# Attention ahead of a chain of matmuls: down-sampled transposes in a bank of their scores, their copies first on ScalarE, and one identity matmul per unit

### Which function is being tuned?

```python
# q, k, v: batch 2, heads 8, positions 576, width 64
q_d, k_d, v_d = (t.reshape(B, H, S // 4, 4, D).mean(axis=3) for t in (q, k, v))
out_d = sm_attn(q_d, k_d, v_d)                 # softmax(q k^T / 8) v
out_local = sm_attn(q, k, v)                   # scores masked to |i - j| < 4
x = tokens(np.repeat(out_d, 4, axis=2) + out_local)          # 1152 x 512
g = x @ w_gate
y = g * sigmoid(g) * (x @ w_val) @ w_out       # 512 -> 1536 -> 512
P = sinkhorn(exp(y @ route), 8)                # 1152 x 8
out = sum(P[:, e:e+1] * (maximum(y @ w1[e], 0) @ w2[e]) for e in range(8))   # 512 -> 1024 -> 512
```

### Which lines change?

Down-sampled transposes go to banks 1 and 2 of their unit, the second scores bank and T_BANK, in place of T_BANK and O_BANK. The scores of the unit after next then wait until those transposes are copied out, and two other waits go: the one of the transposes for the normalisation of the unit two before, and the one of a unit's result transposes for the copy of the transposes of the unit two behind it. On ScalarE the copy of a down-sampled unit's transposes goes ahead of the next unit's exponentials. KEEP rises from 0 to 1, so each unit from 2 to 26 gets one identity matmul of 512 bf16 columns into its T_BANK ahead of its transposes (the loop over KEEP was there before).

```diff
-        KEEP = 0
+        KEEP = 1
...
                 if UNITS[u][1] == "local":
                     src, dst = ps[0:k, bank(u) + T_BANK, 0:HALF * n], pt[0:k, u % 2, 0:HALF * n]
                 else:
-                    src = ps[0:n, bank(u) + T_BANK:bank(u) + O_BANK + 1, 0:HALF * n]
+                    src = ps[0:n, bank(u) + T_BANK - 1:bank(u) + T_BANK + 1, 0:HALF * n]
                     dst = pt[0:n, u % 2, :].rearrange("p (c m) -> p c m", c=QC)
                 nc.scalar.copy(dst, src).then_inc(pt_ready, 1)
...
             for s in steps:
+                copy_first = is_unit(s - T_LAG) and UNITS[s - T_LAG][1] == "down"
+                if copy_first:
+                    copy_transposed(s - T_LAG)
                 if is_unit(s):
                     exponentials(s)
-                if is_unit(s - T_LAG):
+                if is_unit(s - T_LAG) and not copy_first:
                     copy_transposed(s - T_LAG)
...
                 dst = scores(u)
                 if u >= 2:
                     pe.wait_ge(e_ready, u - 1)
+                    if UNITS[u - 2][1] == "down":
+                        pe.wait_ge(pt_ready, u - 1)
...
                 else:
-                    if u >= 2:
-                        pe.wait_ge(xo_ready, u - 1)
                     for kc in range(QC):
                         for m in range(HALF):
-                            last = nc.tensor.transpose(ps[0:n, bank(u) + T_BANK + kc, m * n:(m + 1) * n],
+                            last = nc.tensor.transpose(ps[0:n, bank(u) + T_BANK - 1 + kc, m * n:(m + 1) * n],
                                                        e_t[0:n, u % 2, m, kc * SDC:(kc + 1) * SDC],
                                                        ident[0:n, 0:n])
...
             def unit_result(u):
                 n, _ = shape(u)
                 pe.wait_ge(xo_ready, u + 1)
-                if is_unit(u + 2) and UNITS[u + 2][1] == "down":
-                    pe.wait_ge(pt_ready, u + 3)
```

### Where does the old version spend its time?

The page is one execution under the profiler, slowest core; times in us unless marked ns, Lnnn a source line. Parts: engine busy times, 40 slices in busy tenths (PEclk is TensorE's granted clock), DMA queues, the critical chain, the costliest instruction groups (busy, mean ns, idle before and its releaser), DMA issues.

```text
span 1070.2 us, 17820 instructions
## 1 busy us (share of the span) xinstructions
PE 1050.7 (98%) x6830; PEld 964.1 (90%) x6830; DVE 616.6 (58%) x1055; ACT 428.8 (40%) x783; POOL 28.0 (3%) x43
## 2 busy tenths in 40 slices
PE   9788999999999999999999999999999999999998
PEld 6677999999999889988998998899899889989987
DVE  7778778864676575553644555364455536445532
ACT  6675444444564323431532343153234315323421
POOL 5500000000000000000000000000000000000000
PEclk9999999999999999999999999999999999999999
DMA  9600011122212101300210120021012002101011
GB/s 289 173 2 21 22 59 40 46 74 79 79 61 99 40 21 40 100 21 1 89 48 20 39 98 20 0 90 47 20 39 98 20 0 91 47 20 39 20 39 49
DMA packets 17619, 58.77 MB, mean 55 GB/s; under 512 B 2076, under 2 KB 2076, under 8 KB 17288
## 3 DMA queue, kind: packets, MB, share of 16 engines
q1 hardware_dynamic: 17432, 57.59, 16.8%
q10 hardware_dynamic: 144, 0.59, 0.2%
HBM read 55.81 MB, written 2.36 MB: 54 GB/s over the span
## 4 chain that ended last, share of the span: by engine, by line
PE 94%; DVE 4%; ACT 1%; issue 1%; ACTq 0%; DVEq 0%
PE ps L1590 45%; PE ps L1466 44%; PE ps L1539 1%; PE ps L1492 1%; PE ps L1509 1%; DVE nm L892 1%; PE ps L1566 1%; ACT e_t L516 1%; PE ps L1557 1%; PE ps L1486 0%; DVE w_lo L885 0%; ACT pt L538 0%; DVE xf L926 0%; DVE s_lo L885 0%; PE ps L1708 0%
## 5 line engine op out<-in xcount | busy, mean ns | idle before, releaser
L1466 PE MATMUL ps<-w_hi,h_hi 128*128 128x512 f32 x576 | 224.9, 390 | 0.5 <-DVE h_lo L1328 0.5
L1466 PE MATMUL ps<-w_lo,h_hi 128*128 128x512 f32 x576 | 224.2, 389 | 0.0
L1466 PE MATMUL ps<-w_hi,h_lo 128*128 128x512 f32 x576 | 224.2, 389 | 0.0
L1590 PE MATMUL ps<-x_hi,w_hi 128*128 128x288 f32 x688 | 204.6, 297 | 0.9 <-DVE h L1364 0.4
L1590 PE MATMUL ps<-x_lo,w_hi 128*128 128x288 f32 x688 | 203.8, 296 | 0.0
L1590 PE MATMUL ps<-x_hi,w_lo 128*128 128x288 f32 x688 | 202.7, 295 | 0.0
L786 ACT ACTIVATE h_hi<-h 128x1024 fp32r<-128x1024 f32 (+1 forms) x80 | 77.2, 974 | 240.1 <-PE ps L1466 217.2
L1340 DVE SCALAR_TENSOR_TENSOR acc<-ps,prob_e,acc 128x512 f32<-128x512 f32 x63 | 47.2, 750 | 191.3 <-PE ps L1466 191.3
L1590 PE MATMUL ps<-s_hi,w_hi 128*128 128x288 f32 x516 | 152.6, 296 | 0.9 <-ACT p L702 0.9
L1590 PE MATMUL ps<-s_hi,w_lo 128*128 128x288 f32 x516 | 152.4, 295 | 0.0
L1590 PE MATMUL ps<-s_lo,w_hi 128*128 128x288 f32 x516 | 152.3, 295 | 0.0
(11 more groups left out here) (183 smaller groups left out, 1355.6 us busy)
## 6 DMA issues: line engine op xcount, KB each, us to landing
raw<-w SPq DMA_DIRECT2D x64, 512.0 KB, 3.5
raw<-w_up SPq DMA_DIRECT2D x12, 512.0 KB, 3.6
raw<-w_out SPq DMA_DIRECT2D x16, 384.0 KB, 3.1
vw<-v SPq DMA_DIRECT2D x10, 252.0 KB
qt<-qT SPq DMA_DIRECT2D x4, 576.0 KB, 11.6
v<-v SPq DMA_DIRECT2D x4, 576.0 KB
out<-acc SPq DMA_DIRECT2D x9, 256.0 KB, 2.0
kt<-kT SPq DMA_DIRECT2D x3, 576.0 KB, 18.5
```

The costliest lines, as they stand in the source:

```text
L1466: done = nc.tensor.matmul(dst, a, b, start=first and n == 0, stop=last and n == len(terms) - 1)
L1590: done = nc.tensor.matmul(ps[:, bank + sub, 0:MC], a, b, start=fresh and n == 0, stop=n == len(terms) - 1, skip_group_check=True)
```

### What were the times without the change?

| | |
|---|---|
| median of 3 executions | 1071.3 us (1069.86 to 1073.08) |
| the profiled execution | 1072.17 us, span 1070.2 us |
| busy: TensorE / VectorE / ScalarE | 1050.7 (98%) / 616.6 (58%) / 428.8 (40%) us |
| attention | about 7 to 93 us of the span |
| chain that ended last, by engine | TensorE 94%, VectorE 4%, ScalarE 1%, issue 1% |
| granted TensorE clock, mean | 0.998 |
| granted clock by stretch | 1.00 from 0 to 103 us, 0.83 from 103 to 106, 0.70 from 106 to 110, 1.00 behind |
| TensorE busy by stretch | 20.86 of 20.86 us (66.24 to 87.10), 8.09 of 9.30 (87.1 to 96.4), 4.97 of 6.60 (96.4 to 103) |
| VectorE busy by stretch | 15.28 of 17.41 us (12.09 to 29.5), 7.36 of 7.50 (29.5 to 37), 19.37 of 20.86 (66.24 to 87.10) |

### What did the forecast say?

No engine was taken as full in the down-sampled units; a chain of waits caused by TensorE's order bound them. -5.6 + 3.4 = -2.2 us, with the clock -2.9 us, gave 1068.4 us, range 1065.5 to 1071.8.

### Did it help?

Faster: a run takes 0.55% less time than it did.

The changed kernel took 1065.25 us (median of 5, 1064.94 to 1066.07) against 1071.3 us: ratio 0.9945, 95% interval 0.9931 to 0.9958. In the profiled executions the span fell by 7.0 us, from 1070.2 to 1063.2 us; the profiled execution of the kernel before took 1072.17 us, 0.87 above its median, and that of the changed kernel was its median.

The account below looks back on a forecast made before the run.

Parts of the forecast that it names:

- A ring through ScalarE's copy and the result's wait sets the down-sampled rounds; after the change TensorE sets them.: Eight down-sampled units: a chain of waits takes 3.65 us a step; without that wait TensorE's own work of 2.76 us sets it.
- A round falls from 3.65 to 2.9 us, seven to eight of them, -5.6 us.: Down-sampled attention units: seven to eight steps save 0.75 us each, about -5.6 us.
- TensorE's own sum: Down-sampled step: scores, transposes, values and result take 2.54 us, with the new 512-column matmul at 0.22 us 2.76 us.
- the 0.14 us a round that I added for VectorE's lateness: Down-sampled step: VectorE's 2.4 us with its latencies is near TensorE's 2.76 us, so 2.9 us was taken.
- The identity matmul costs 2.4 us behind the down-sampled units.: Local units, TensorE-only chain of 2.48 us a step: some 8 steps after the down-sampled ones and 3 at the end, +2.4 us.
- The identity matmul costs about 1.0 us ahead of the down-sampled units, of which VectorE may hide a part.: About 5 local steps before the down-sampled units: +1.0 us, partly hidden perhaps by VectorE's full stretch from 28 to 37 us.
- Denser work may spare 0.7 us of the clock's dip.: Granted clock of 0.70 at 106 to 110 us: denser TensorE work before may spare part, moving -2.2 to -2.9 us.
- The 1.7 us that I took as lost in the whole dip: At 106 to 110 us, after TensorE was partly idle, the granted clock of 0.70 was taken to lose 1.7 us.

### Why the time fell, and by more than was forecast

**The cause.** The time fell because ScalarE's copy of the down-sampled transposes no longer stands behind the next unit's exponentials. Before, each of these rounds was a closed ring: scores, row maxima on VectorE, exponentials, then the copy, then the result transposes that waited for it, then the next scores. One such round in the chain of waits of the kernel before (L1557 the result, L926 VectorE's addition of that result, L892 the row maxima, L516 the exponentials, L538 the copy):

```profile
45.99 0.33 PE ps L1557 x2
...
46.34 0.75 DVE xf L926
47.09 0.68 DVE nm L892
...
48.07 0.90 ACT e_t L516 x3
48.97 0.54 ACT pt L538
...
49.64 0.33 PE ps L1557 x2
```

The chain names VectorE's addition and not the scores. Both wait for the result, and the addition ended last, at 47.09 us, while TensorE was past the scores at 46.88: the two ways round the ring were 0.2 us apart. The timeline shows what the order on ScalarE cost. TensorE ended a unit's transposes at 47.57 us (46.88 + 0.69), and their copy began only at 48.86, behind the exponentials:

```profile
46.88 0.69 PE L1516 MATMUL ps<-ident,e_t 72*72 72x72 f32 x8
...
47.79 1.18 ACT L516 ACTIVATE e_t<-ps,nm 72x144 f32<-72x144 f32 x4 [0.89 <-DVE nm L892]
...
48.86 0.64 ACT L538 COPY pt<-ps 72x576 f32<-72x576 f32 x1
```

So the copy stood ready for 1.29 us before it ran, the first 0.22 us of them with ScalarE idle, waiting for the maxima of the next unit, and the rest behind that unit's exponentials. The Trainium skill, "TensorE: Matmul & The Clock Gate", section "Architectural detail: the array is 16× 32×32, not 1× 128×128", says that ScalarE takes its queue strictly in order; the trace agrees, with these 0.22 us of idle time beside a copy that was ready.

**What each part is worth.** With the early copy as the only edit the kernel took 1065.66 us against 1072.13, 6.5 us less. With the new banks as the only edit it took 1069.81 us, 2.3 us less. Both without the identity matmul took 1062.44 us, 9.7 us less. In the profiles the stretch of the down-sampled rounds, from the start of unit 11's row maxima to that of unit 17's values, fell from 30.21 us by 7.13 with the early copy alone, by 2.53 with the banks alone, by 8.89 with both and by 8.07 with the matmul too. Moving the banks while the late copy stayed only took the result transposes out of the ring, 3.35 us a round in place of 3.65. Beside the early copy the banks are worth 1.76 us in this stretch, 1.21 of them before unit 11's values. With the early copy and the old banks TensorE stood idle for 0.89 and 0.69 us ahead of the transposes of the first two down-sampled units, waiting for a normalisation while VectorE was pooling, and the new banks take that wait away; no run took it away by itself. The other 0.55 us lie in the six rounds that follow, 15.83 us in place of 16.38.

The identity matmul is a loss. Alone it cost 1.6 us (ratio 1.0015). In the changed kernel the profiles give it 0.82 us in the down-sampled rounds and 1.22 us in the local ones, 2.04 in all. By the medians the change without it is faster by 2.8 us (1062.44 against 1065.25, measured apart). But all five executions of the changed kernel had a mean granted clock of 0.998, and the three without the matmul that had this clock too have a median of 1063.3 us, 1.95 less, as the stretches have it.

**The prediction, point by point.**

- *A ring through ScalarE's copy and the result's wait sets the down-sampled rounds; after the change TensorE sets them.* Right. The chain there went from mostly VectorE and ScalarE to TensorE alone, which is busy 21.96 of 22.14 us.
- *A round falls from 3.65 to 2.9 us, seven to eight of them, -5.6 us.* This is the step that failed most: the direction held, the size was 2.5 us short. From unit 11's to unit 17's values six rounds took 16.20 us (41.85 to 58.05), 2.70 each, and the old ones averaged 3.69 (38.58 to 64.42 in seven rounds), so about 1.0 us a round was saved and not 0.75; the stretch of eight rounds saved 8.07 us. TensorE's own sum had been 2.76 us, and the 0.14 us a round that I added for VectorE's lateness did not come, though VectorE is now 91% busy in the stretch: a unit's result is wanted a whole round after its values. In the changed kernel one unit's values ended at 45.54 us, VectorE had normalised them by 46.21, and the result transposes that read them began at 48.03. The identity matmul, in that sum with 0.22 us, cost 0.82 us in eight rounds, 0.10 each. And the -5.6 us are seven and a half rounds where eight took part.
- *The identity matmul costs 2.4 us behind the down-sampled units.* The second term that failed. Measured 1.22 us for eight of them, 0.15 each. I counted eleven at 0.22; there are nine, units 18 to 26, and the first stands ahead of unit 17's values. The price was the chain's length for a pair of matmuls of 252 columns. The net price is lower because the transposes behind the long matmul became cheaper: their piece of the chain shrank from 0.56 to 0.41 us, and their weight loads began at 67.90 us, right behind the long matmul's start at 67.89, and ran beside it, where before they had begun together with the transposes (both at 75.55). The Trainium skill, "TensorE: Matmul & The Clock Gate", section "Wait — 56ns, not 53.3ns?", says that back-to-back matmuls of 512 columns start 215.7 ns apart at the full clock. The trace comes near it where such matmuls do stand back to back, each with a weight load of its own: in the expert layers of the changed kernel nine of them started at 1049.62 to 1051.44 us, 0.23 us apart at a granted clock of 1.00. For the single one among short transposes that figure is too high, since the net price measured is lower.
- *The identity matmul costs about 1.0 us ahead of the down-sampled units, of which VectorE may hide a part.* VectorE hid all. TensorE's rounds there grew (24.19 to 26.81, 2.62 us, against 2.45), yet unit 11's row maxima began at 35.91 us against 36.03, and with the matmul alone at 35.79, since from 28 us on the chain runs mostly through VectorE.
- *Denser work may spare 0.7 us of the clock's dip.* It did not: the clock was 0.78 in the same 7.6 us, 12.4 us behind the start of unit 27's values, before and after, and the stretch to the end differs by 0.03 us. The 1.7 us that I took as lost in the whole dip were too much as well: profiles with and without it differ by 0.74 to 0.94 us there.

In sum: forecast -5.6 + 3.4 - 0.7 = -2.9 us; measured in the profiles -8.07 + 1.22 - 0.12 - 0.03 = -7.0 us, by the medians -6.05. The mechanism was right. The step that failed is the size of its terms: the saving of a round was taken too small, and the matmul's price too high.

### What carries over to other kernels?

In a software pipeline over engines that take their work in order, look at what a ready copy stands behind: if the copy's reader stands, on another engine, ahead of the work that the next round's operation waits for, the two lags have closed into a ring. Here the order of two lines was then worth more (7.13 us of the stretch) than moving the buffer (2.53). When a ring opens, take the busiest engine's own sum from the chain's pieces as the new round, and add an allowance only for a wait that can be named. An extra matmul is free only where TensorE waits for something else; price it where TensorE sets the pace, by the growth of a round (0.15 us here) and not by its own length (0.32 us in the chain).

### What did the runs show of the hardware?

A dip of the granted clock came and went between executions whose TensorE work was alike. Behind the attention TensorE is busy 8.9 of 12.4 us in every profile. The kernel before had 0.78 over the next 7.6 us, and worked through them without a pause:

```profile
91.44:103.84 12.40, 8.88 (x67) 8.27 (x65) 10.34 (x22) 5.74 (x13) 0.00 (x0) 1.00 0.14 44
103.84:111.44 7.60, 7.60 (x46) 7.60 (x47) 5.97 (x14) 2.36 (x6) 0.00 (x0) 0.78 0.00 0
```

The 0.78 is a mean of both levels: in each whole microsecond from 105 to 108 us the granted clock was 0.50 of full speed (1.2 GHz), and from 109 us on it was 1.00 (2.4 GHz). The changed kernel had the same 0.78, and so had the early copy alone and the banks alone. The change without the identity matmul and the identity matmul alone had 1.00 there, and TensorE did more work (50 matmuls against 46) in 6.97 us and was idle for 0.63. Where the dip was missing the stretch from unit 27's values to the end was 977.98 and 977.99 us, where it came 978.73 to 978.92, so it costs 0.74 to 0.94 us.

Neither the identity matmul nor the rest of the change decides it, since the mean granted clock differs between executions of one kernel. Of the five executions of the change without the matmul two had a mean granted clock of 1.000 over the whole span and three 0.998; of the ten of the matmul alone three had 1.000, one 0.999 and six 0.998; and the 21 of the kernel before lie from 0.995 to 1.000. All five of the changed kernel had 0.998, too few to say whether the change makes the dip more frequent. What decides it was not tried.
